# Seven token pairs instead of four by seven products in the first network, with the transforms packed into fewer steps and late groups routed through DRAM

## The edit

Pairs go from 4 to 7 (14 tiles), so the plain steps ahead of them go from 240 to 144. The transforms get lists of steps and end at step 111; `s4` makes both halves of a group in one bank, at most one group a step. Each stage has one bank (`SPEC` for `s2`, `LINE` for `s1` and late `s4`, `INV` for `s3` and early `s4`) where `s1`, `s2` and late `s4` had two. Groups that belong to pairs are copied by ACT into a ring of four tiles and stored to DRAM; each pair loads its four operands from there. The filter's sum `add_y` moves from DVE to GpSimd. The outputs of a pair get two tiles of their own ahead of their store.

```diff
-    PAIRS1 = 4
+    PAIRS1 = 7
...
+    V_OUT = 4
...
+    v_d = nc.dram_tensor("v_scratch", [P, CH, 2 * PAIRS1 * T], F32, kind="Internal").ap()
...
+        v_out, at = place_ring(at, "v_out", V_OUT, [P, CH, GT])
...
-        SPEC, INV, ACC = 3, 5, 6
+        SPEC, LINE, INV, ACC = 3, 4, 5, 6
...
-        S1_FROM, S1_EVERY = [None, 2 - FRONT1, 62, 125], [None, 1, 1, 2]
-        S2_FROM, S2_EVERY = [None, 26, 89, 167], [None, 3, 3, 3]
+        S1_AT = [list(range(2, 14)), list(range(14, 46, 2)), list(range(46, 78, 2))]
+        S2_AT = [list(range(22, 58, 3)), list(range(58, 82, 2)), list(range(84, 108, 2))]
+        S3_LAG = [5, 5, 5]
         EARLY = -5
-        A1_LOAD, SUM1_AT, T1_AT, SPLIT1_AT = 206, [217, 222], 230, 232
-        RAW_AT = 207
+        LINE_FREE = S1_AT[2][-1] + 2
+        A1_LOAD, SUM1_AT, T1_AT, SPLIT1_AT = 115, [120, 125], 130, 133
...
+        def s1_bank(j):
+            return SPEC + j % 2 if j < FRONT1 else LINE
...
+            jobs, left = {}, list(range(G0, GROUPS))
+            for n in range(3, BREAK):
+                if n < LINE_FREE and s3_at(n) is not None:
+                    continue
+                can = []
+                for g in left:
+                    b = g // PGS
+                    if b and (n < LINE_FREE or n < S2_AT[b - 1][-1] + S3_LAG[b - 1] + S4_AFTER):
+                        continue
+                    if n < NF1 * ring_free(g) + 2 or any(h < g and v_spans(h) for h in left if v_spans(g)):
+                        continue
+                    can.append((0 if ring_due(g) < n + 14 else 1 if not v_spans(g) else 2, g))
+                if can and (n - max(jobs, default=0) >= 2 or n >= LINE_FREE):
+                    g = min(can)[1]
+                    assert n < ring_due(g), (n, g)
+                    jobs[n] = g
+                    left.remove(g)
...
+        def s4_bank(g):
+            return INV if g < PGS else LINE
...
-                if g >= G0 + 2:
-                    sp.wait_ge(s4_done, s4_count(g - 2, CH - 1))
+                wait(sp, s4_done, turn - 1)
                 for k in range(PAIR):
-                    sp.dma_start(b_in[g % 2][k:ROWS:PAIR, :, :], b_rows(b, k, PAIR * i, PAIR * (i + 1)))\
-                      .then_inc(b_loaded[g % 2], 16)
+                    sp.dma_start(b_in[turn % 2][k:ROWS:PAIR, :, :], b_rows(b, k, PAIR * i, PAIR * (i + 1)))\
+                      .then_inc(b_loaded[turn % 2], 16)
+
+            def store_v(g):
+                i = RAW_TURN[g]
+                (at, lo, size), = raw_spans(g)
+                sp.wait_ge(v_raw_copied, raw_count(i))
+                sp.dma_start(v_d[:, :, at:at + size], v_out[i % V_OUT][:, :, lo:lo + size])\
+                  .then_inc(v_stored[i % V_OUT], 16)
+
+            def load_yq(k):
+                if k == 0:
+                    sp.wait_ge(s1_done, PGS * (B - 1))
+                    for h in range(3):
+                        sp.wait_ge(a_stored[h], 16 * PGS * (B - 1) // 3)
+                elif k == 1:
+                    sp.wait_ge(h_done, BREAK)
+                    sp.wait_ge(s4_done, len(S4_ORDER))
+                else:
+                    sp.wait_ge(seven_done, seven1_count(4, HALF1 * (k - 1) - 1))
+                for h in range(V_OUT):
+                    sp.wait_ge(v_stored[h], 16 * (raw_stored(k, h) if k == 0 else -(-(len(RAW_ORDER) - h) // V_OUT)))
+                for j, half, c in ((B22, 1, 1), (T1, 1, 0), (B11, 0, 0), (B21, 0, 1)):
+                    at = T * (2 * k + half)
+                    sp.dma_start(yq_raw[k % 2][j][:, :], v_d[:, c, at:at + T]).then_inc(yq_loaded[k % 2], 16)
...
-                u = s2_at(n + 8)
+                u = s2_at(n + 6)
                 if u is not None:
                     load_a(u)
-                u = s2_at(n + 4)
+                u = s2_at(n + 2)
                 if u is not None:
                     load_filter(u)
-                g = s4_group_at(n + 5)
+                g = s4_at(n + 5)
                 if g is not None:
                     load_b(g)
+                g = s4_at(n - 1)
+                if g is not None and raw_spans(g):
+                    store_v(g)
                 if t > 0 and f == 4:
                     store_z(t - 1)
                 if A1_LOAD <= n < A1_LOAD + CHUNKS1:
                     load_a1_raw(n - A1_LOAD)
+                if n == A1_LOAD + CHUNKS1:
+                    load_yq(0)
...
+                turn = S4_TURN[g]
+                if turn < 2:
                     pool.wait_ge(m0_done, 2 * UPS)
                 else:
-                    pool.wait_ge(s4_done, s4_count(g - 2, CH - 1))
-                pool.dma_start(w4[g % 2][:, :, :], w4_table[g % PGS]).then_inc(w4_loaded[g % 2], 16)
+                    pool.wait_ge(s4_done, turn - 1)
+                pool.dma_start(w4[turn % 2][:, :, :], w4_table[g % PGS]).then_inc(w4_loaded[turn % 2], 16)
+
+            def add_y(u):
+                pool.wait_ge(m_re_done, u + 1)
+                pool.wait_ge(m_im_done, u + 1)
+                nc.gpsimd.tensor_tensor(y_sum[u % 2][:, :, :], y_sum[u % 2][:, :, :], m_im[u % 2][:, :, :], ALU.add)\
+                  .then_inc(y_sum_done, 1)
...
+                g = s4_at(n + 5)
                 if g is not None:
                     load_w4(g)
+                u = s2_at(n - 1)
+                if u is not None:
+                    add_y(u)
...
-            def high_v(g, c):
-                act.wait_ge(s4_done, s4_count(g, c))
-                bank = INV if g < RAW_G else SPEC + c
-                if v_spans(g) and ring_before(g) is not None:
-                    act.wait_ge(h_done, NF1 * (ring_before(g) + 1))
+            def high_v(g):
+                act.wait_ge(s4_done, S4_TURN[g] + 1)
+                both = psum[:, s4_bank(g), 0:CH * GT].rearrange("p (c n) -> p c n", c=CH)
+                if v_spans(g) and ring_free(g) > 0:
+                    act.wait_ge(h_done, NF1 * ring_free(g))
                 for col, lo, size in v_spans(g):
-                    copy(v_hi[:, c, col:col + size], psum[:, bank, lo:lo + size]).then_inc(v_hi_done, 1)
-                if raw_spans(g) and raw_count(g, c) == len(raw_spans(g)):
-                    act.wait_ge(s1_done, PGS * (B - 1))
-                    act.wait_ge(x_lo_done, PGS * (B - 1))
-                    for h in range(3):
-                        act.wait_ge(a_stored[h], 16 * PGS * (B - 1) // 3)
-                for i, col, lo, size in raw_spans(g):
-                    copy(v_raw[i][:, c, col:col + size], psum[:, bank, lo:lo + size]).then_inc(v_raw_copied, 1)
+                    copy(v_hi[:, :, col:col + size], both[:, :, lo:lo + size]).then_inc(v_hi_done, 1)
+                for at, lo, size in raw_spans(g):
+                    i = RAW_TURN[g]
+                    wait(act, v_stored[i % V_OUT], 16 * (i // V_OUT))
+                    copy(v_out[i % V_OUT][:, :, lo:lo + size], both[:, :, lo:lo + size]).then_inc(v_raw_copied, 1)
...
-                if k == 0:
-                    act.wait_ge(s_sum_done, 4 * CHUNKS1)
-                    act.wait_ge(v_raw_copied, raw_count(GROUPS - 1, CH - 1))
-                elif k == 1:
-                    act.wait_ge(h_done, BREAK)
-                    if p == 5:
-                        act.wait_ge(z_stored, 16 * FIRST)
-                else:
+                act.wait_ge(yq_loaded[k % 2], 16 * 4 * (k // 2 + 1))
+                if k >= 2:
                     act.wait_ge(seven_done, seven1_count(4, HALF1 * (k - 1) - 1))
                 if ORDER1[p] in (T1, T2, T3, T4):
                     act.wait_ge(t_sum_done, 4 * (k + 1))
-                copy(yq_hi[k % 2][ORDER1[p]][:, :], yq_raw(k, ORDER1[p])).then_inc(zq_hi_done, 1)
+                copy(yq_hi[k % 2][ORDER1[p]][:, :], yq_raw[k % 2][ORDER1[p]][:, :]).then_inc(zq_hi_done, 1)
...
                 pe.wait_ge(x_lo_done, j + 1)
-                wait(pe, s1_copied, j - 1)
+                wait(pe, s1_copied, j - 1 if j < FRONT1 else j)
                 if j == 0:
                     pe.wait_ge(m0_done, 2 * UPS)
-                wait(pe, m_im_done, UPS * (j // PGS))
                 for i in range(PAIR):
-                    last = product(psum[0:ROWS, SPEC + j % 2, i * D:(i + 1) * D],
+                    last = product(psum[0:ROWS, s1_bank(j), i * D:(i + 1) * D],
...
-                wait(pe, m_re_done, u - 1)
-                wait(pe, turned_done, 2 * (u - 1))
-                transform(0, SPEC + u % 2, a_hi[u % 2], a_lo[u % 2]).then_inc(spec_done, 1)
+                wait(pe, m_re_done, u)
+                wait(pe, turned_done, 2 * u)
+                transform(0, SPEC, a_hi[u % 2], a_lo[u % 2]).then_inc(spec_done, 1)
...
-            def s4(g, c, s3_jobs):
-
-                pe.wait_ge(b_loaded[g % 2], 16 * PAIR * ((g - G0) // 2 + 1))
-                pe.wait_ge(w4_loaded[g % 2], 16 * ((g - G0) // 2 + 1))
-                if g < RAW_G:
-                    bank = INV
+            def s4(g, s3_jobs):
+
+                turn = S4_TURN[g]
```

(111 more changed lines are left out.)

144 lines of the change are left out of this document (54 added, 90 removed).

## The program it belongs to

```python
X = np.fft.rfft(x, axis=1)                       # x: 4 x 3008 x 256, float32
y = np.fft.irfft(X * (filt_r + 1j * filt_i), n=3008, axis=1)
x = y.reshape(12032, 256)
h = x @ moe_w_in                                 # 256 -> 2048
x = (np.maximum(h, 0.0) ** 2) @ moe_w_out        # 2048 -> 256
g = x @ moe2_w_gate                              # 256 -> 1536
val = x @ moe2_w_val                             # 256 -> 1536
out = (g / (1.0 + np.exp(-g)) * val) @ moe2_w_out   # 1536 -> 256
```

## Where the time went without the edit

| | |
|---|---|
| time, median of 3 | 2286.77 us (2286.33 to 2287.27) |
| span of the profiled execution | 2284.2 us |
| PE busy | 2270.6 us, 99% |
| DVE busy | 1610.8 us, 71% |
| ACT busy | 1265.9 us, 55% |
| POOL busy | 76.5 us, 3% |
| DMA | 147.67 MB, mean 65 GB/s |
| chain that ended last | PE 94%, DVE 2%, ACT 2%, issue 1% |

### One profiled run, no edit

The page is one execution under the profiler, slowest core; times in us unless marked ns, Lnnn a source line. Parts: engine busy times, 40 slices in busy tenths (PEclk is TensorE's granted clock), DMA queues, the critical chain, the costliest instruction groups (busy, mean ns, idle before and its releaser), DMA issues.

```text
span 2284.2 us, 30908 instructions
## 1 busy us (share of the span) xinstructions
PE 2270.6 (99%) x10569; PEld 1882.0 (82%) x10569; DVE 1610.8 (71%) x2610; ACT 1265.9 (55%) x2371; POOL 76.5 (3%) x137
## 2 busy tenths in 40 slices
PE   9999999999999999999999999999999999999999
PEld 6788888888888888888888888888888888888887
DVE  6657656765576467777668777777777777777776
ACT  5656655655565456666665555555555555555554
POOL 3100100000000100000000000000000000000000
PEclk9999999999999999999999999999999999999999
DMA  9734443433242310000023101101001011011000
GB/s 287 209 97 133 123 136 110 132 114 98 87 135 83 122 43 10 19 1 19 19 72 104 51 1 38 38 1 37 25 13 38 1 37 37 1 38 38 1 19 19
DMA packets 88668, 147.67 MB, mean 65 GB/s; under 512 B 10060, under 2 KB 38700, under 8 KB 88512
## 3 DMA queue, kind: packets, MB, share of 16 engines
q1 hardware_dynamic: 80080, 131.39, 17.8%
q0 software_dynamic: 8432, 14.31, 2.3%
HBM read 98.99 MB, written 46.66 MB: 64 GB/s over the span
## 4 chain that ended last, share of the span: by engine, by line
PE 94%; DVE 2%; ACT 2%; issue 1%; POOL 0%; DVEq 0%; ACTq 0%
PE psum L1818 30%; PE psum L1820 30%; PE psum L1819 30%; PE psum L1949 2%; DVE g_full L1516 1%; PE psum L1840 1%; ACT g_hi L966 0%; ACT prod L1101 0%; POOL y L940 0%; PE psum L1827 0%; DVE m L1391 0%; DVE psum L1503 0%; ACT turned L966 0%; ACT e_full L966 0%; ACT yq_hi L966 0%
## 5 line engine op out<-in xcount | busy, mean ns | idle before, releaser
L1532 DVE SCALAR_TENSOR_TENSOR prod<-psum,act_out 128x512 f32<-128x512 f32 (+1 forms) x256 | 172.4, 674 | 275.4 <-ACT act_out L1116 274.3
L966 ACT ACTIVATE g_hi<-g_full 128x512 fp32r<-128x512 f32 x392 | 247.1, 631 | 168.7 <-DVE g_full L1516 79.1
L1116 ACT ACTIVATE act_out<-psum 128x512 f32<-128x512 f32 (+1 forms) x256 | 149.6, 584 | 296.5 <-PE psum L1820 293.8
L1350 DVE TENSOR_TENSOR g_lo<-g_full,g_hi 128x512 fp32r<-128x512 f32 x392 | 268.1, 684 | 56.5 <-ACT g_hi L966 52.4
L1818 PE MATMUL psum<-g_hi,m_hi 128*128 128x512 f32 (+1 forms) x768 | 305.1, 397 | 1.1 <-ACT z_raw L966 0.7
L1820 PE MATMUL psum<-g_hi,m_lo 128*128 128x512 f32 (+1 forms) x768 | 296.8, 386 | 0.0
L1819 PE MATMUL psum<-g_lo,m_hi 128*128 128x512 f32 (+1 forms) x768 | 295.4, 385 | 0.0
L1818 PE MATMUL psum<-g_hi,m_out 128*128 128x512 f32 (+1 forms) x576 | 221.9, 385 | 0.3 <-DVE g_lo L1350 0.3
L1819 PE MATMUL psum<-g_lo,m_out 128*128 128x512 f32 (+1 forms) x576 | 221.6, 385 | 0.0
L1820 PE MATMUL psum<-g_hi,m_out 128*128 128x512 f32 (+1 forms) x576 | 221.5, 385 | 0.0
L1818 PE MATMUL psum<-zq_hi,s_hi 128*128 128x512 f32 x528 | 205.7, 390 | 0.2 <-DVE prod L1566 0.2
(11 more groups left out here) (169 smaller groups left out, 4594.1 us busy)
## 6 DMA issues: line engine op xcount, KB each, us to landing
filt_in<-filt SPq DMA_DIRECT2D x36, 512.0 KB, 4.0
zq_raw<-z_scratch SPq DMA_DIRECT2D x44, 256.0 KB, 3.5
x_in<-x SPq DMA_DIRECT2D x48, 192.0 KB, 3.2
A_scratch<-a_out SPq DMA_DIRECT2D x48, 192.0 KB, 2.1
a_in<-A_scratch SPq DMA_DIRECT2D x36, 256.0 KB, 3.9
B_scratch<-b_out SPq DMA_DIRECT2D x36, 256.0 KB, 2.3
b_in<-B_scratch SPq DMA_DIRECT2D x96, 96.0 KB, 2.6
z_scratch<-z_raw SPq DMA_DIRECT2D x15, 512.0 KB, 4.1
```

The costliest lines, as they stand in the source:

```text
L966: return nc.scalar.activation(dst, src, ACT.Copy)
L1116: nc.scalar.activation(act_out[n % 2][:, 0:w], psum[:, n % 3, 0:w], ACT.Relu).then_inc(relu_done, 1)
L1350: return nc.vector.tensor_tensor(dst, full, as_f32(hi), ALU.subtract)
L1532: nc.vector.scalar_tensor_tensor(out=prod[n % 2][:, 0:w], in0=psum[:, n % 3, 0:w], scalar=0.0, in1=act_out[n % 2][:, 0:w], op0=ALU.max, op ...
```

## Expected

TensorE, busy for 99% of the span, was taken as the bound. The terms -16 + 7 + 16 + 8 gave +15 us; as ring slack may hide part, +11 was likeliest: 2298 us, range 2272 to 2316.

## Timing with the edit

The kernel now needs 3.7% more time.

The changed kernel takes 2370.1 us (2368.3 to 2375.7) against 2286.6 us before; the ratio is 1.0371, 95% interval 1.0356 to 1.0385.

What follows compares the result with a forecast made beforehand.

Steps and rivals of the forecast that it cites:

- The saving: Seven-product stage on TensorE: three more pairs save 72 matmuls at 0.2285 us, 16.4 us, all on the path.
- The forward transform on one bank: Twelve back-to-back forward pieces share one bank; each waits about 0.6 us for the previous piece's copy, 7 us in all.
- The store behind the load: SyncE stores late groups behind spectrum loads: 5.0 us a turn against 3.66; 12 of the last 16 groups pay, 16 us.
- The failed step: Filter's sum moved from DVE to GpSimd: taken as free, no time added.
- the 8 us put on the steps in which all transforms run: Ring store wait in the earlier run of late groups, where transforms fill 0.7 us of each step: about 8 us, discounted.
- The strongest other side: SyncE runs further ahead, store already landed: only the saving and some first wait remain, about 2274 us; chance of faster 0.28.

## Afterwards

### Why the prediction was right in direction and wrong in size

The forecast was 2298 us, slower by 11 us, in a range of 2272 to 2316 us: 16 us saved by three more pairs, against 7, 16 and 8 us of waits. Measured were 2370.1 us, slower by 84 us.

The main cause of the 84 us is a lookahead in two in-order queues. The loads for the late product `s4` were placed five steps ahead, but such a load may go only when the product two turns earlier has ended, and with a product in each step that is one of a later step. SyncE and GpSimd stood at that wait, and what was due now stood behind it: GpSimd's sum of the filter, and SyncE's store that frees a ring tile. With the lookahead at three steps instead of five and nothing else altered the kernel took 2289.7 instead of 2370.1 us. The five steps are not new, the kernel before has them too; new are the products of `s4` step after step while the transforms still run, and the sum and the store behind the loads.

Below, "the mended kernel" is the changed kernel with the sum and the store put ahead of the loads, a lookahead of three steps (five for the first products), two banks for the forward transform's first pieces, the weights for the sums loaded three steps earlier, and a pair's last splits one slice earlier. It took 2275.6 us.

**The saving.** The prediction put three more pairs at 72 matmuls x 0.2285 us = 16.4 us. The count is right, and the price holds nearly: a matmul without waits takes 0.2267 us. In time a pair is worth a little less, 4.5 us instead of 5.5: the mended kernel took 2275.6 us with 7 pairs and 2289.1 us with 4. Eight slices that also prepare the next pair take 82.9 us, where eight at 10.20 us would take 81.6. In the changed kernel 6.6 us of the saving were lost in the slices, a term that the prediction did not have; with the last splits of a pair one slice earlier a pair's eight slices went from 83.6 to 82.8 us.

**The forward transform on one bank.** The prediction had each of twelve pieces wait 0.6 us for the copy of the one ahead, 7 us; measured 4.9 us between the changed kernel and the mended one, and 4 us of time with two banks alone. The mechanism was right; in half of the steps there was no wait.

**The store behind the load.** The prediction read the loop of product, two loads issued, store, copy, and put it at 5.0 us a turn and 16 us in the last run of groups. This step was right, and nearly right in size: measured were 5.6 us a turn, and 19 us over the ten steps in which it ran. The step ahead of them took 10.3 instead of 3.7 us, by a term that the prediction did not have: the load of the weights for the sums stood in the same queue. Together that is 25.6 us (65.9 against 40.3). With the store ahead of the load, 17.7 us of the 25.6 came back; with the weights' load three steps earlier as well, the rest did.

**The failed step.** It was "the sum moved to GpSimd, I take as free", and with it the 8 us put on the steps in which all transforms run. These are steps 77 to 111, and they lost 57.4 us (200.4 us against 143.0 in the mended kernel), seven times the 8. With the sum alone put ahead of the weight loads 37 of the 57 us came back (163.1 us). The other 20 are the store's loop in these steps, which the 8 us were meant for, so that term was too small as well. The sum itself was a gain where it could start: on VectorE it cost 6.8 us in the mended kernel. But it had been placed in GpSimd's program behind a weight load that waits for the product three steps on, and the inverse transform that needs the sum stands just one step behind that product (four steps on from the sum's place, five from the forward transform). So the product waited for the inverse transform, the inverse for the sum, and the sum for a product: a ring that closes once in two steps, at 13.3 us a turn where two such steps of the mended kernel take 8.7. The prediction worked through SyncE's program and says nothing of GpSimd's. With the sum ahead of the loads in the same queue the kernel took 2330.8 us; with the sum back on VectorE 2342.8 us.

**What hid behind it.** The two loops share the same steps, so their cures don't add up one by one: the store's cure alone gave 7 us in these steps. Both orders mended gave 2305.2 us, and 12 us still lay there (155.9 against 143.6 us) until the lookahead itself was cut. In the turn looked at, SyncE, held up by its wait, had five transfers to issue ahead of the store, the filter's load among them, and the store then took 5.3 us to land. How the 12 us part between the issuing and the landing no run shows.

**The clock.** The prediction had no term for it. Mean granted clock was 0.93 from 350 to 550 us and 0.88 from 585 to 655 us, against 1.00 before the stalls and 1.00 in the run with a lookahead of three. Behind a stall that ended at 455.75 us matmuls start 0.42 to 0.43 us apart, and later ones 0.22 to 0.23 (start, length, engine, line):

```profile
458.10 0.63 PE L1846 MATMUL psum<-g_hi,m_lo 128*128 128x512 f32 x1
458.52 0.63 PE L1844 MATMUL psum<-g_hi,m_hi 128*128 128x512 f32 x1
...
465.51 0.39 PE L1846 MATMUL psum<-v_hi,m_lo 128*128 128x512 f32 x1
465.73 0.39 PE L1844 MATMUL psum<-v_hi,m_hi 128*128 128x512 f32 x1
```

These are the two levels, 1.2 and 2.4 GHz. If all lost clock had been busy time it would be 200 x 0.07 + 70 x 0.12 = 22 us, an estimate from above. The busy time points the same way: in steps 77 to 111 and 121 to 132 TensorE was idle for 57 us, and busy for 26 us more than with the same matmuls in the mended kernel (160.3 + 49.3 against 143.0 + 40.3 us). What of the 26 us is clock, and what the matmuls at the edges of the stalls, which overlap with no other, is open: no run parts the clock from the waits that came with it. Nor does every stall bring the lower level: behind the next one, which ended at 468.89 us after 2.3 us, matmuls start 0.23 us apart. The Trainium skill, TensorE: Matmul & The Clock Gate, Part 1, says that an idle array is at half clock and that activity releases it; the trace agrees in the ratio of the two spacings.

**The strongest other side.** The prediction said that if SyncE ran further ahead than it had read, so that the store had already landed, the time would be about 2274 us. The mended kernel takes 2275.6 us, 10 us less than the kernel before, but that it comes so near is partly luck: the cure was a queue that runs less far ahead, and the changed kernel with that cure alone takes 2289.7 us. The rest came from edits of which this part of the prediction says nothing.

### What to carry to other kernels

When work is packed closer, look at every queue that issues loads ahead: a load placed k steps early does no good if what frees its buffer is a product of a later step, and everything behind it in that queue inherits the wait. Put work that another engine is waiting for ahead of loads whose turn has not come, or give the load a lookahead that fits its buffers: here, with two buffers and a product in each step, three steps were better than five, and for the first products, which come further apart, five were better than three (2275.6 against 2280.1 us). And before "off the critical engine" is priced at nothing, write down what stands ahead of it in its new queue and what that waits for: if the chain comes back to the product that needs it, count the turn's length.

### What the runs showed of the hardware

- SyncE needs 0.4 to 0.6 us to issue one of these transfers (two spectrum loads 1.20 us, a store 0.60 us), so five ahead of a store delay it by 2.9 us (432.29 to 435.17 in the run with both orders mended). That store then took 5.3 us to land; in the end stretch of the changed kernel the same store took 2.5 us.
- The sum of 128 x 512 takes 0.69 us on VectorE. On GpSimd it takes 1.3 to 1.4 us in steps 77 to 111 of the changed kernel and mostly 1.6 us, at most 2.21 us, in the steps ahead, where VectorE is busier; over all 36 the median is 1.60 us. The Trainium skill, GPSIMD Engine Reference, 3.1, has such an add, at 2048 elements, 1.96 times slower than on VectorE; here it is 1.9 times at 1.31 us and 2.3 at the median. It still paid to move it: with the sum on VectorE the mended kernel took 6.8 us more, nearly all of it in steps 14 to 77, where VectorE is busy for 66 to 75% and GpSimd for 9 to 6% (in the run with the sum on VectorE).
- In the stretches with waits the granted clock was lower (0.93 and 0.88), so a stall can cost more than its length. From 350 to 550 us it was 1.00 once the waits were gone, with 188 instead of 144 GB/s of traffic, so the traffic was not what held it down.
